# Tokens of slots 8 to 24 turned by block transposes over a DRAM exchange, y in two buffers

## Chip, cores and metric

The kernel runs on one core of one Trainium2 chip. The metric is the device time of one execution in microseconds. The kernel before took 744.62 us, the median of three runs (742.53 to 746.62).

## What is computed

Three layers follow each other. A causal attention with a cumulative bias makes x (4 batches, 576 tokens, 512 features). A mixture of 8 experts takes it: every token goes to one expert, and the expert of a token can depend on the token before it. A gated feed-forward layer with a convolution over three tokens ends the work.

```python
for s in range(S):
    e = fresh_e if s == 0 or local_gate[b, s] < 0.5 else prev_e
    h = np.maximum(x[b, s] @ w1[e], 0.0)        # 512 -> 1024
    out[b, s] = p[e] * (h @ w2[e])              # 1024 -> 512
...
h = np.maximum(x @ w_in, 0.0)
out = h * sigmoid(conv3(h)) @ w_out
```

## The kernel before

The first 200 us are the attention, the last 230 us the feed-forward layer. Between them lie the routing and the expert layers, which the change touches.

**Slots.** The 2304 tokens are sorted by expert into 25 slots of 128 tokens, so that each slot belongs to one expert. GpSimd gathers the rows of each slot from DRAM into `x_slots[:, s, :]`, one token a partition (`gather_slots`, L1176), with four semaphores that slots share in turn.

**One slot on TensorE** (`tensor_experts`, L1325). A matmul needs the feature on the partition, so each slot's x is turned: four transposes of 128x128 into the PSUM bank `x_bank` (`turn_x`, L1326; slot 0 in `turn_first_x`). VectorE moves it from there to `xs_tr` or `xs_other` in two parts, a rounded high part and the rest as low part (`move_x`, L1458). `hidden(s)` (L1352) is 24 matmuls with w1, L1365; `output(s)` (L1371) is 24 matmuls with w2, L1382. High and low parts of both operands give three matmuls where one would do. The loop L1425 issues, for each slot from 3 on: the turn of slot s + 1, hidden(s), output(s - 3).

**The turn of h** has been on VectorE from slot 3 on. `relu(s)` (L1484) writes h from PSUM to SBUF in an order by quarters. SyncE writes it to DRAM (`h_write`, L1243: one transfer of 512 KB) and reads it back (`h_read`, L1249: four transfers of 128 KB), so that what is left to do is a transpose within blocks of 32x32. VectorE does that in `h_turned` (L1466, two transposes of 128x512 at L1470), and `move_h_blocks` makes the high and low parts. The buffers for what comes back are the parts of `x_slots` that are used up.

**VectorE's list** (`vector_experts`, L1445) is, for each slot s: move_y(s - 4), move_h_blocks(s - 3), relu(s), h_turned(s - 2), move_x(s + 2).

**SyncE's list** (`sync_experts`, L1239) is, for each slot s from 3 on: the store of y of slot s - 4 to the sorted rows in DRAM, h_write(s), h_read(s). A read waits until its write has landed (h_out) and until the block transposes of two slots before have emptied its buffer (h_blocks). y has one buffer, `y_sb`, which VectorE fills in `move_y` (L1521) once the store of the slot before has landed.

**Weights.** w1 and w2 of an expert are loaded by transfers of 2 MB that ScalarE issues (`load_weights`, L890) once the matmuls of the expert two before are done. ScalarE then makes the high parts (L904), GpSimd the low parts (L914), and the matmuls wait for these with a count that depends on the slot. Partition p holds the rows p, p + 128, p + 256 and p + 384 of w1.

**Buffers.** `late` is a tile of 128x512 that the routing uses for small results; it is free after `vector_weights` (L1165).

Of the kernel before, what the change touches and what calls it, by code (L numbers as in the profile page):

```python
# [7 lines left out]
P = 128  # L8
F32 = mybir.dt.float32
# [763 lines left out]
def mixture(nc, ctx, sems, region, identity, attend, x_rows, y_sorted, w_gate, w_local, w1, w2, w_in, conv_w, w_out, out, h_turn):  # L773
    N, D = x_rows.shape
    B, S, _ = out.shape
    E, _, F = w1.shape
# [110 lines left out]

    CONSTS = 8

    def load_weights(eng, n, w, matrix):  # L890

        eng.dma_start(raw[n][w][:, :].rearrange("p (c f) -> p c f", f=(F, D)[w]),
                      matrix.rearrange("(c p) f -> p c f", p=P)).then_inc((w1_loaded, w2_loaded)[w][n], 16)

    def piece_of(n, piece):

# [62 lines left out]
    def sync_between(sp, p):  # L959

        part = p - 2
        if 0 <= part < 2 * (PIECES + 2):
            piece, quarter = part // 2, part % 4
            if part % 2:
                sp.wait_ge(first_loaded[part // 2], 16)
            n, w = piece // PIECES, piece % PIECES // 2
            matrix, width = ((w1, w2)[w][n], (F, D)[w])
            rows = (D, F)[w] // 4
            sp.dma_start(raw[n][w][:, quarter * (WE // 4):(quarter + 1) * (WE // 4)].rearrange("p (c f) -> p c f", f=width),
                         matrix[quarter * rows:(quarter + 1) * rows, :].rearrange("(c p) f -> p c f", p=P)).then_inc(first_loaded[part // 2], 16)  # L970

    def sync_route(sp):
        sp.wait_ge(logit_ready, B)
# [221 lines left out]
    h_bank, ht_bank, x_bank, y_banks = wide_bank[0], wide_bank[1], bank[0], (row_bank[0], bank[1])  # L1195
    BY_PE = 3
    BEHIND = 3
    h_swapped = [x_slots[:, 2 * n:2 * n + 2, :].rearrange("p s d -> p (s d)") for n in range(2)]
# [3 lines left out]
    HT_OTHER = 9  # L1202
    h_out, h_back, h_blocks = sem("h_out"), [sem(f"h_back{n}") for n in range(2)], sem("h_blocks")

    def h_of(s):
# [18 lines left out]
    y_ready, y_stored = sem("y_ready"), sem("y_stored")  # L1224
    y_zero, last_zeroed = sem("y_zero"), sem("last_zeroed")
    gathered = [sem(f"gathered{n}") for n in range(TB)]
    BODY = (TB - 1) * P
    LAST = (SLOTS - 1) * P

# [9 lines left out]
    def sync_experts(sp):  # L1239
        sp.wait_ge(y_zero, 1)  # L1240
        sp.dma_start(y_sorted[LAST:LAST + P, :], y_sb[:, :]).then_inc(last_zeroed, 16)

        def h_write(s):  # L1243
            n, i = s % 2, s - BY_PE
            sp.wait_ge(h_ready, 2 * s + 2)
            above(sp, h_back[n], 16 * QUARTERS * (i // 2))
            sp.dma_start(h_turn[n], h_of(s)).then_inc(h_out, 16)

        def h_read(s):  # L1249
            n, i = s % 2, s - BY_PE  # L1250
            sp.wait_ge(h_out, 16 * (i + 1))
            above(sp, h_blocks, 2 * i - 2)
            for g in range(QUARTERS):
                sp.dma_start(h_swapped[n][g * Q:(g + 1) * Q, :].rearrange("p (i c) -> p i c", i=QUARTERS),
                             h_turn[n][:, g * F // QUARTERS:(g + 1) * F // QUARTERS].rearrange("(i r) c -> r i c", r=Q))\
                    .then_inc(h_back[n], 16)

        def y_store(s):
            sp.wait_ge(y_ready, s + 1)
            sp.dma_start(y_sorted[s * P:(s + 1) * P, :], y_sb[:, :]).then_inc(y_stored, 16)  # L1260

        y_store(0)
        y_store(1)
        for s in range(BY_PE, SLOTS - 1):
            if s == 5:
                y_store(2)
            elif s >= 7:
                y_store(s - BEHIND - 1)
            h_write(s)
            h_read(s)  # L1270
        for s in range(SLOTS - 1 - BEHIND - 1, SLOTS - 1):
            y_store(s)

        for t in range(TB):
            sp.wait_ge(gathered[t], 16)
        sp.wait_ge(y_ready, SLOTS)
        sp.dma_start(y_sorted[LAST:LAST + P, :], y_sb[:, :]).then_inc(y_stored, 16)

    def scalar_experts(act):

        def slots_upto(e):
            return act.value_load(free_i[0:1, e:e + 1], min_val=1, max_val=SLOTS)

        def first_matrix(e):
            act.wait_ge(h_done, 2 * slots_upto(e - 2))
            load_weights(act, e % 2, 0, w1[e] if e < E else w_in)
# [12 lines left out]
        high_parts(act, 0, 1, 0)  # L1299
        for e in range(2, E):  # L1300
            first_matrix(e + 1)
            high_parts(act, (e + 1) % 2, (e + 1) // 2, 0)
            second_matrix(e)
            high_parts(act, e % 2, e // 2, 1)
        second_matrix(E)
        high_parts(act, 0, E // 2, 1)

    def pool_experts(pool):
# [9 lines left out]
            low_parts(pool, e, 1)  # L1318
        low_parts(pool, E, 1)

    def quarters_of_half(s, half):
        by_quarter = h_of(s).rearrange("p (g k c) -> p g k c", g=QUARTERS, k=KF)
        return by_quarter[:, :, half * HK:(half + 1) * HK, :].rearrange("p g k c -> p k g c")

    def tensor_experts(pe):  # L1325
        def turn_x(s):  # L1326

            pe.wait_ge(slot_loaded[s % GATHERS], 16 * (s // GATHERS + 1))
            above(pe, xs_ready, s)
            for kb in range(KD):  # L1330
                last = nc.tensor.transpose(x_bank[:, kb * P:(kb + 1) * P],  # L1331
                                           x_slots[:, s, kb * P:(kb + 1) * P], identity[:, :])
            last.then_inc(xs_turned, 1)

        def turn_first_x():

            pe.wait_ge(slot_loaded[0], 16)
            for kb in range(KD):
                at = kb % 2 * P
                last = nc.tensor.transpose(bank[kb // 2][:, at:at + P], x_slots[:, 0, kb * P:(kb + 1) * P], identity[:, :])  # L1340
                if kb == 1:
                    last.then_inc(half_turned, 1)
            last.then_inc(xs_turned, 1)
# [79 lines left out]
        output(1)  # L1423
        turn_h(2)
        for s in range(BY_PE, SLOTS - 1):  # L1425
            turn_x(s + 1)
            hidden(s)
            if s == 4:
                output(2)
            elif s >= 6:  # L1430
                output(s - BEHIND)
# [13 lines left out]
    def vector_experts(dve, then):  # L1445
# [187 lines left out]
    def pool_block(pool):  # L1633
# [4 lines left out]
                .then_inc(gathered[t % TB], 16)  # L1638

        pool.wait_ge(last_zeroed, 16)  # L1640
        pool.wait_ge(y_stored, 16 * (SLOTS - 1))
# [4 lines left out]
        pool.wait_ge(y_stored, 16 * SLOTS)  # L1646
        for t in range(TB, 2 * TB):
            gather(t)
        for n in range(len(h_pad)):
# [243 lines left out]
def program(nc, q, k, v, s, w_gate, w_local, w1, w2, w_in, conv_w, w_out, out):  # L1893
# [9 lines left out]
    cum_dram = dram("cum_rows", (B * H, S))  # L1903
    y_sorted = dram("y_sorted", (slots * P, D))
    h_turn = dram("h_turn", (2, P, F))

    with ExitStack() as keep:
        identity = keep.enter_context(nc.sbuf_tensor("identity", [P, P], F32))
# [6 lines left out]
        att, mix = mixture(nc, always, keep, region, identity, attend, x_rows, y_sorted,  # L1915
                           w_gate, w_local, w1, w2, w_in, conv_w, w_out, out, h_turn)
        keep.callback(region.close)
        block = keep.enter_context(nc.Block())

# [54 lines left out]
```

## Time and profile before

| | us |
|---|---|
| median of three runs | 744.62 |
| profiled execution, whole | 744.3 |
| its span | 742.6 |
| TensorE busy in the span | 720.5 |
| VectorE busy | 458.7 |
| GpSimd busy | 328.4 |
| ScalarE busy | 316.1 |

The span runs from the first instruction to the last; the whole execution is 1.7 us longer. TensorE is busy nearly all of the time, with a short dip where the routing is. Busy is not yet the bound: the chain of waits tells which work ended last at each point, and the share of an engine in it is what a shorter list on that engine can give back. Between 300 and 490 us the kernel is in the expert layers with one slot like the next.

### The profile page before, as it was taken

What the parts mean: (1) busy time and instruction counts of PE and PEld (TensorE: products, weight loads), DVE (VectorE), ACT (ScalarE), POOL (GpSimd) and SP (SyncE); (2) the same over time, 40 slices, a digit from 0 to 9 for tenths busy, and PEclk for the clock granted to TensorE, in tenths of its full rate; (3) what the DMA queues carried; (4) which work ended last, traced back from release to release, by engine and by line L of the source; (5) the groups of instructions that cost most, each with busy time, mean ns of one, the idle gap of its engine ahead of it and who ended that gap; (6) DMA issues with size and microseconds to landing.
All of it is one profiled execution on the core that took longest, in us unless ns stands there. A gap on an engine that the chain in (4) does not pass through costs nothing.

```text
span 742.6 us, 13519 instructions
## 1 busy us (share of the span) xinstructions
PE 720.5 (97%) x4227; PEld 591.8 (80%) x4227; DVE 458.7 (62%) x1088; ACT 316.1 (43%) x634; POOL 328.4 (44%) x442
## 2 busy tenths in 40 slices
PE   8999999999979599999999999999999999999998
PEld 6676767767678487888888888888899889889986
DVE  5777778778766355566575665666399445536610
ACT  5777878778430022221412223020488335436620
POOL 8759888898236334644637647240521100000000
PEclk9999999999999799999999999999999999999999
DMA  8988888784075548786768877641421110000011
GB/s 177 217 213 227 207 224 229 210 206 134 17 216 159 137 164 273 252 271 232 256 210 300 255 241 254 220 138 44 142 64 30 43 36 15 30 30 14 29 43 56
DMA packets 114966, 115.35 MB, mean 155 GB/s; under 512 B 63804, under 2 KB 84052, under 8 KB 114900
## 3 DMA queue, kind: packets, MB, share of 16 engines
q1 hardware_dynamic: 94372, 68.54, 32.5%
q10 hardware_dynamic: 17056, 34.69, 14.2%
q0 software_dynamic: 3472, 11.28, 5.6%
q8 instruction: 38, 0.62, 0.3%
q14 instruction: 28, 0.23, 0.1%
HBM read 87.14 MB, written 27.34 MB: 154 GB/s over the span
## 4 chain that ended last, share of the span: by engine, by line
PE 67%; DVE 2%; another core or an unknown queue 2%; issue 1%; DMA 1%; ACT 0%; DVEq 0%; POOLq 0%; ACTq 0%
PE wide_bank L1365 18%; PE wide_bank L1694 14%; PE row_bank L1733 13%; PE row_bank L1382 9%; PE bank L1382 9%; PE bank L1331 1%; PE bank L1663 1%; DMA x_slots<-x_rows,token_of 1%; PE wide_bank L1404 0%; PE bank L1683 0%; PE wide_bank L28 0%; PE bank L1340 0%; PE row_bank L1683 0%; DVE y_sb L1524 0%
## 5 line engine op out<-in xcount | busy, mean ns | idle before, releaser
L914 POOL TENSOR_TENSOR ring<-raw_w,ring 128x2048 fp32r<-128x2048 f32 x28 | 128.7, 4619 | 117.2 <-ACT ring L904 117.2
L904 ACT ACTIVATE ring<-raw_w 128x2048 fp32r<-128x2048 f32 x30 | 55.8, 1908 | 209.3 <-DMA raw_w<-in_moe_w_dram 174.7
L1694 PE MATMUL wide_bank<-x_tr,ring 128*128 128x288 f32 x768 | 107.7, 297 | 0.0
L1694 PEld LDWEIGHTS wide_bank<-x_tr,ring 128*128 128x128 f32 x768 | 103.2, 188 | 0.9
L1733 PE MATMUL row_bank<-ring,g_tr 128*128 128x512 f32 x432 | 100.2, 390 | 0.0
L690 ACT ACTIVATE prob<-score,row_min 128x128 f32<-128x128 f32 (+2 forms) x144 | 83.4, 580 | 38.5 <-PE turn_ps L362 25.6
L1733 PEld LDWEIGHTS row_bank<-ring,g_tr 128*128 128x128 f32 x432 | 80.4, 188 | 16.2
L1785 DVE SCALAR_TENSOR_TENSOR conv<-h_pad,conv_col,conv 128x576 f32<-128x576 f32 x64 | 52.3, 817 | 53.8 <-ACT conv L1846 52.5
L252 POOL TENSOR_SCALAR bias<-ncum_row,cum_col 128x128 f32<-128x128 f32 (+3 forms) x128 | 66.8, 532 | 36.4 <-DVE row_min L551 33.4
L551 DVE CUSTOM_DVE_ANT_0 score<-score_ps,bias 128x128 f32<-128x128 f32 (+2 forms) x144 | 69.2, 514 | 19.9 <-issue 13.6
L1365 PE MATMUL wide_bank<-ring,xs_tr 128*128 x312 | 78.0, 406 | 3.3 <-DVE xs_tr L1456 1.8
L1382 PE MATMUL row_bank<-ring,h_tr 128*128 x312 | 73.4, 390 | 0.1
L1365 PEld LDWEIGHTS wide_bank<-ring,xs_tr 128*128 128x128 f32 x312 | 59.7, 195 | 16.6 <-issue 4.1
L1382 PEld LDWEIGHTS row_bank<-ring,h_tr 128*128 128x128 f32 x312 | 58.4, 188 | 12.9 <-issue 0.9
L1365 PE MATMUL wide_bank<-ring,xs_other 128*128 x288 | 68.5, 393 | 0.0
L1365 PEld LDWEIGHTS wide_bank<-ring,xs_other 128*128 128x128 f32 x288 | 53.2, 188 | 10.6
L1636 POOL DMA_INDIRECT y_tok<-y_sorted,place_i x20 | 20.2, 1008 | 77.2 <-PE bank L1663 46.7
L362 PE MATMUL turn_ps<-identity,prob 128*128 128x128 f32 x320 | 50.1, 279 | 1.0 <-ACT rest_tr L708 0.6
L362 PEld LDWEIGHTS turn_ps<-identity,prob 128*128 128x128 f32 x320 | 36.4, 141 | 11.6 <-issue 5.0
L322 PE MATMUL score_ps<-k_tr,q_tr 64*128 64x128 f32 (+3 forms) x256 | 44.9, 469 | 0.1
L1382 PE MATMUL bank<-ring,h_tr_other 128*128 x192 | 44.8, 389 | 0.0
L1837 ACT ACTIVATE h_pad<-wide_bank 128x576 f32<-128x576 f32 x32 | 20.9, 653 | 55.7 <-PE wide_bank L1694 55.4
(254 smaller groups left out, 1127.7 us busy)
## 6 DMA issues: line engine op xcount, KB each, us to landing
raw_w<-in_moe_w_dram ACTq DMA_DIRECT2D x12, 2048.0 KB, 11.2
x_slots<-h_turn SPq DMA_DIRECT2D x84, 128.0 KB, 2.9
ncum_row<-cum_rows SPq DMA_DIRECT2D x15, 512.0 KB, 4.9
y_sorted<-y_sb SPq DMA_DIRECT2D x26, 256.0 KB, 3.0
raw_w<-in_moe_w_dram SPq DMA_DIRECT2D x12, 512.0 KB, 4.4
h_turn<-h_sb SPq DMA_DIRECT2D x11, 512.0 KB, 5.3
h_turn<-x_slots SPq DMA_DIRECT2D x10, 512.0 KB, 7.2
ncum_tail<-cum_rows SPq DMA_DIRECT2D x32, 144.0 KB, 4.4
```

Source lines behind the costliest of these rows:

```text
L252: return nc.gpsimd.tensor_scalar(out, row, col, 1.0, ALU.add, ALU.mult)
L322: nc.tensor.matmul(out[:, hh, 0:(i + 1) * P], q_tr[u][at, i * P:(i + 1) * P], k_tr[u][at, 0:(i + 1) * P], start=True, stop=True).then_inc( ...
L362: last = nc.tensor.transpose(bank[:, at + j * P:at + (j + 1) * P], prob[unit(p, n) % 4][:, j * P:(j + 1) * P], identity[:, :])
L551: nc.vector.tensor_tensor_reduce(out=o, in0=a, in1=b, scale=1.0, scalar=3.0e38, op0=ALU.add, op1=ALU.min, accum_out=row_min[:, at % 4:at % ...
L690: nc.scalar.activation(prob[at % 4][:, 0:w], score[at % 3][:, 0:w], ACT.Exp, bias=row_min[:, at % 4:at % 4 + 1], scale=-1.0, accum_out=row ...
L904: nc.scalar.activation(high, whole, ACT.Copy).then_inc(high_ready, 1)
L914: nc.gpsimd.tensor_tensor(low, whole, high.bitcast(F32), ALU.subtract).then_inc(low_ready, 1)
L1365: last = nc.tensor.matmul(h_bank[:, half, :], xs_both[s % 2][:, a, kb, :], ring[:, bass.ds(n, 1), b, at:at + FH].rearrange("p a c -> p (a ...
L1382: last = nc.tensor.matmul(y_banks[s % 2][:, :], ht_of(s)[:, a, kb, :], ring[:, bass.ds(n, 1), 2 + b, kb * D:(kb + 1) * D].rearrange("p a c ...
L1694: last = nc.tensor.matmul(wide_bank[j % 2][:, half, 0:HALF], ring[:, 0, w, col:col + P], x2_tr[:, x, kb, at:at + HALF], start=kb == 0 and ...
L1733: last = nc.tensor.matmul(row_bank[outs % 2][:, :], g_tr[:, a, kb, lo:hi], ring[:, 0, 2 + w, kb * D:(kb + 1) * D], start=kb == 0 and (a, w ...
L1785: ins = V.scalar_tensor_tensor(c[:, :], h[:, k:k + S], conv_col[:, k * KF + f:k * KF + f + 1], c[:, :], ALU.mult, ALU.add)
```

## The change

Slots 8 to 24 (`X_BY_PE = 8`) are no longer turned by TensorE. SyncE writes the gathered slot to a DRAM tensor `x_turn` (one transfer of 256 KB), six slots ahead, and reads it back in place with four transfers of 64 KB, four slots ahead. Partition 32 g + r then holds, for i from 0 to 3, the features 128 g to 128 g + 127 of token 32 i + r. VectorE transposes within blocks of 32x32 into `x_bank`, reading each fourth element, so that partition p gets the features 4 p + k for k from 0 to 3. This is an order of features other than that of four plain transposes, so w1 is loaded to match: partition p holds the rows 4 p to 4 p + 3, which lie side by side in DRAM (16 KB), and the TensorE turns of slots 0 to 7 read each fourth column. w_in is loaded as before. y alternates between `y_sb` and `y_other` (which lies in `late`) with a semaphore each. On SyncE the read of h opens the next round instead of closing its own.

```diff
-    def load_weights(eng, n, w, matrix):
+    def load_weights(eng, n, w, matrix, whole_rows=False):
+        to = raw[n][w][:, :] if whole_rows else raw[n][w][:, :].rearrange("p (c f) -> p c f", f=(F, D)[w])
+        rows = matrix.rearrange("(p c) f -> p (c f)", p=P) if whole_rows else matrix.rearrange("(c p) f -> p c f", p=P)
+        eng.dma_start(to, rows).then_inc((w1_loaded, w2_loaded)[w][n], 16)
...
+        def x_write(s):
+            n, i = s % 4, (s - X_BY_PE) // 4
+            sp.wait_ge(slot_loaded[s % GATHERS], 16 * (s // GATHERS + 1))
+            sp.dma_start(x_turn[s], x_slots[:, s, :]).then_inc(x_out[n], 16)
+
+        def x_read(s):
+            n, i = s % 4, (s - X_BY_PE) // 4
+            sp.wait_ge(x_out[n], 16 * (i + 1))
+            for g in range(QUARTERS):
+                sp.dma_start(x_slots[g * Q:(g + 1) * Q, s, :].rearrange("p (i c) -> p i c", i=QUARTERS),
+                             x_turn[s][:, g * P:(g + 1) * P].rearrange("(i r) c -> r i c", r=Q)).then_inc(x_back[n], 16)
...
+        x_write(X_BY_PE)
         for s in range(BY_PE, SLOTS - 1):
+            if s > BY_PE:
+                h_read(s - 1)
             if s == 5:
                 y_store(2)
             elif s >= 7:
                 y_store(s - BEHIND - 1)
+            if X_BY_PE <= s + 4 < SLOTS:
+                x_read(s + 4)
+            if s + 6 < SLOTS:
+                x_write(s + 6)
             h_write(s)
-            h_read(s)
+        h_read(SLOTS - 2)
...
+    def every_fourth(s, kb):
+        return x_slots[:, s, :].rearrange("p (c k) -> p k c", k=KD)[:, kb, :]
...
                 last = nc.tensor.transpose(x_bank[:, kb * P:(kb + 1) * P],
-                                           x_slots[:, s, kb * P:(kb + 1) * P], identity[:, :])
+                                           every_fourth(s, kb), identity[:, :])
...
-            turn_x(s + 1)
+            if s + 1 < X_BY_PE:
+                turn_x(s + 1)
...
+        def turn_x_blocks(s):
+            n, i = s % 4, (s - X_BY_PE) // 4
+            dve.wait_ge(x_back[n], 16 * QUARTERS * (i + 1))
+            dve.wait_ge(xs_ready, s)
+            V.transpose(x_bank[:, :].rearrange("p (k i r) -> p k i r", k=KD, i=QUARTERS),
+                        x_slots[:, s, :].rearrange("p (i c k) -> p k i c", i=QUARTERS, k=KD)).then_inc(xs_turned, 1)
...
         def move_y(s):
             dve.wait_ge(y_done, s + 1)
-            above(dve, y_stored, 16 * s)
-            V.tensor_copy(y_sb[:, :], y_banks[s % 2][:, :]).then_inc(y_ready, 1)
+            above(dve, y_stored[s % 2], 16 * (s // 2))
+            V.tensor_copy(y_both[s % 2][:, :], y_banks[s % 2][:, :]).then_inc(y_ready, 1)
...
             h_turned(s - 2)
+            if X_BY_PE <= s + 2 < SLOTS:
+                turn_x_blocks(s + 2)
             if s + 2 < SLOTS:
                 move_x(s + 2)
```

The first loads of w1 (`sync_between`, quarters of 512 KB during the attention) take every fourth row in the same way.

## Rows read from the trace of the kernel before

**Rows 1.** The page: busy us, share of the span, instructions of each engine.

```profile
PE 720.5 (97%) x4227; PEld 591.8 (80%) x4227; DVE 458.7 (62%) x1088; ACT 316.1 (43%) x634; POOL 328.4 (44%) x442
```

**Rows 2.** Busy us by engine from 300 to 490, clock, DMA share, GB/s.

```profile
300.00:490.00 190.00, 190.00 (x871) 156.97 (x870) 117.49 (x183) 44.65 (x24) 104.87 (x24) 1.00 0.74 243
```

**Rows 3.** Chain of waits in order of time: start, us, what.

```profile
303.12 0.44 PE bank L1331 x4
...
360.60 5.49 PE wide_bank L1365 x24
...
445.60 5.44 PE row_bank L1382 x24
...
485.14 0.44 PE bank L1331 x4
```

**Rows 4.** The same stretch, L1331 alone: PE busy (count), PEld busy (count).

```profile
300.00:490.00 190.00, 10.17 (x68) 8.42 (x68) 1.00 0.74 243
```

**Rows 5.** VectorE's timeline: start, us, operation, idle time before and its end.

```profile
355.37 1.31 DVE L1470 STREAM_TRANSPOSE wide_bank<-x_slots 128x512 f32<-128x512 f32 x2
360.64 0.69 DVE L1462 CAST xs_other<-bank 128x512 fp32r<-128x512 f32 x1 [3.96 <-PE bank L1331]
...
378.08 1.31 DVE L1470 STREAM_TRANSPOSE wide_bank<-x_slots 128x512 f32<-128x512 f32 x2
```

**Rows 6.** Instructions on `late`: ns min/median/max; L1167 reads in order, L1171 by steps.

```profile
L1167 DVE TENSOR_REDUCE late<-late x1: 310/310/310, 233.5 to 233.5; 128x20 f32<-128x160 f32 x1
...
L1171 DVE TENSOR_REDUCE weight<-late x1: 432/432/432, 234.9 to 234.9; 128x20 f32<-128x160 f32 x1
```

**Rows 7.** Waits of SyncE's queue, then of VectorE: us, times, longest.

```profile
SPq L1254 <- DMA h_turn<-h_sb: 55.4, 11, 8.9
SPq L1254 <- DMA h_turn<-x_slots: 54.0, 10, 8.2
...
SPq L22 <- DVE wide_bank L1470: 13.5, 16, 0.9
...
DVE y_sb L1524 <- DMA y_sorted<-y_sb: 3.6, 4, 1.7
```

**Rows 8.** SyncE's timeline: start, us, what it issues.

```profile
355.48 0.34 SPq L1247 DMA_DIRECT2D h_turn<-x_slots  x1
364.30 1.74 SPq L1254 DMA_DIRECT2D x_slots<-h_turn  x4
...
457.81 0.43 SPq L1260 DMA_DIRECT2D y_sorted<-y_sb  x1
458.50 0.34 SPq L1247 DMA_DIRECT2D h_turn<-h_sb  x1
462.14 1.74 SPq L1254 DMA_DIRECT2D x_slots<-h_turn  x4
...
469.08 0.34 SPq L1247 DMA_DIRECT2D h_turn<-x_slots  x1
471.72 1.74 SPq L1254 DMA_DIRECT2D x_slots<-h_turn  x4
```

**Rows 9.** GpSimd's timeline: the last gather of x.

```profile
249.03 0.95 POOL L1179 DMA_INDIRECT x_slots<-x_rows,token_of  x1 [0.31 <-issue]
```

**Rows 10.** Busy us by engine in a short stretch, as rows 2.

```profile
348.40:352.30 3.90, 3.90 (x21) 3.21 (x20) 2.94 (x5) 0.00 (x0) 0.00 (x0) 1.00 0.99 399
```

**Rows 11.** Timelines of ScalarE, then GpSimd: one w2 load and its parts.

```profile
417.01 0.40 ACTq L892 DMA_DIRECT2D raw_w<-in_moe_w_dram  x1
429.91 3.72 ACT L904 ACTIVATE ring<-raw_w 128x2048 fp32r<-128x2048 f32 x2 [12.60 <-DMA raw_w<-in_moe_w_dram]
...
431.90 9.18 POOL L914 TENSOR_TENSOR ring<-raw_w,ring 128x2048 fp32r<-128x2048 f32 x2 [7.14 <-ACT ring L904]
```

**Rows 12.** The page, DMA issues: w_in and h reads, KB each, us to landing.

```profile
x_slots<-h_turn SPq DMA_DIRECT2D x84, 128.0 KB, 2.9
...
raw_w<-in_moe_w_in_dram ACTq DMA_DIRECT2D x1, 2048.0 KB, 9.9
```

More of the change, by code:

```diff
@@ L770, in attention, with mixture @@
     return sync_part, pool_part, tensor_part, vector_part, scalar_part, x_stored, X_STORES, logit_ready, x_ready
-def mixture(nc, ctx, sems, region, identity, attend, x_rows, y_sorted, w_gate, w_local, w1, w2, w_in, conv_w, w_out, out, h_turn):
+def mixture(nc, ctx, sems, region, identity, attend, x_rows, y_sorted, w_gate, w_local, w1, w2, w_in, conv_w, w_out, out, h_turn, x_turn):
     N, D = x_rows.shape
@@ L888, in mixture @@
     CONSTS = 8
-    def load_weights(eng, n, w, matrix):
-        eng.dma_start(raw[n][w][:, :].rearrange("p (c f) -> p c f", f=(F, D)[w]),
-                      matrix.rearrange("(c p) f -> p c f", p=P)).then_inc((w1_loaded, w2_loaded)[w][n], 16)
+    def load_weights(eng, n, w, matrix, whole_rows=False):
+        to = raw[n][w][:, :] if whole_rows else raw[n][w][:, :].rearrange("p (c f) -> p c f", f=(F, D)[w])
+        rows = matrix.rearrange("(p c) f -> p (c f)", p=P) if whole_rows else matrix.rearrange("(c p) f -> p c f", p=P)
+        eng.dma_start(to, rows).then_inc((w1_loaded, w2_loaded)[w][n], 16)
     def piece_of(n, piece):
@@ L968, in sync_between @@
             rows = (D, F)[w] // 4
+            source = matrix[quarter * rows:(quarter + 1) * rows, :].rearrange("(c p) f -> p c f", p=P) if w else \
+                matrix.rearrange("(p c) f -> p c f", c=KD)[:, quarter:quarter + 1, :]
             sp.dma_start(raw[n][w][:, quarter * (WE // 4):(quarter + 1) * (WE // 4)].rearrange("p (c f) -> p c f", f=width),
-                         matrix[quarter * rows:(quarter + 1) * rows, :].rearrange("(c p) f -> p c f", p=P)).then_inc(first_loaded[part // 2], 16)
+                         source).then_inc(first_loaded[part // 2], 16)
     def sync_route(sp):
@@ L1197, in mixture @@
     BEHIND = 3
+    X_BY_PE = 8
     h_swapped = [x_slots[:, 2 * n:2 * n + 2, :].rearrange("p s d -> p (s d)") for n in range(2)]
@@ L1202, in mixture @@
     HT_OTHER = 9
+    x_out, x_back = [sem(f"x_out{n}") for n in range(4)], [sem(f"x_back{n}") for n in range(4)]
     h_out, h_back, h_blocks = sem("h_out"), [sem(f"h_back{n}") for n in range(2)], sem("h_blocks")
@@ L1223, in mixture @@
     h_done, h_ready, ht_turned, ht_high, ht_ready = (sem(n) for n in ("h_done", "h_ready", "ht_turned", "ht_high", "ht_ready"))
-    y_ready, y_stored = sem("y_ready"), sem("y_stored")
+    y_ready, y_stored = sem("y_ready"), [sem(f"y_stored{n}") for n in range(2)]
     y_zero, last_zeroed = sem("y_zero"), sem("last_zeroed")
     gathered = [sem(f"gathered{n}") for n in range(TB)]
+    y_other = nc.alloc_sbuf_tensor_at("y_other", [P, D], F32, offset=address(late))
+    y_both = (y_sb, y_other)
     BODY = (TB - 1) * P
@@ L1259, in y_store @@
             sp.wait_ge(y_ready, s + 1)
-            sp.dma_start(y_sorted[s * P:(s + 1) * P, :], y_sb[:, :]).then_inc(y_stored, 16)
+            sp.dma_start(y_sorted[s * P:(s + 1) * P, :], y_both[s % 2][:, :]).then_inc(y_stored[s % 2], 16)
+        def x_write(s):
[8 more added lines that the diff above has]
+                             x_turn[s][:, g * P:(g + 1) * P].rearrange("(i r) c -> r i c", r=Q)).then_inc(x_back[n], 16)
         y_store(0)
         y_store(1)
+        x_write(X_BY_PE)
         for s in range(BY_PE, SLOTS - 1):
+            if s > BY_PE:
+                h_read(s - 1)
             if s == 5:
@@ L1276, in sync_experts @@
         sp.wait_ge(y_ready, SLOTS)
-        sp.dma_start(y_sorted[LAST:LAST + P, :], y_sb[:, :]).then_inc(y_stored, 16)
+        sp.dma_start(y_sorted[LAST:LAST + P, :], y_sb[:, :]).then_inc(y_stored[0], 16)
     def scalar_experts(act):
@@ L1285, in first_matrix @@
             act.wait_ge(h_done, 2 * slots_upto(e - 2))
-            load_weights(act, e % 2, 0, w1[e] if e < E else w_in)
+            load_weights(act, e % 2, 0, w1[e] if e < E else w_in, e < E)
         def second_matrix(e):
@@ L1339, in turn_first_x @@
                 at = kb % 2 * P
-                last = nc.tensor.transpose(bank[kb // 2][:, at:at + P], x_slots[:, 0, kb * P:(kb + 1) * P], identity[:, :])
+                last = nc.tensor.transpose(bank[kb // 2][:, at:at + P], every_fourth(0, kb), identity[:, :])
                 if kb == 1:
@@ L1640, in pool_block @@
         pool.wait_ge(last_zeroed, 16)
-        pool.wait_ge(y_stored, 16 * (SLOTS - 1))
+        for n in range(2):
+            pool.wait_ge(y_stored[n], 16 * (SLOTS // 2))
         for t in range(TB):
@@ L1645, in pool_block @@
             gather(t)
-        pool.wait_ge(y_stored, 16 * SLOTS)
+        pool.wait_ge(y_stored[0], 16 * (SLOTS // 2 + 1))
         for t in range(TB, 2 * TB):
@@ L1905, in program @@
     h_turn = dram("h_turn", (2, P, F))
+    x_turn = dram("x_turn", (N // P + E - 1, P, D))
     with ExitStack() as keep:
@@ L1915, in program @@
         att, mix = mixture(nc, always, keep, region, identity, attend, x_rows, y_sorted,
-                           w_gate, w_local, w1, w2, w_in, conv_w, w_out, out, h_turn)
+                           w_gate, w_local, w1, w2, w_in, conv_w, w_out, out, h_turn, x_turn)
         keep.callback(region.close)
```

## Prediction

> **What bounds the kernel now.** I read the page first: TensorE is busy 97% of the span, VectorE 62% [rows 1]. Of the stage that the change touches, the expert layers from 300 to 490 us, the stretch view says that TensorE works 190.0 of 190 us at clock 1.00, while VectorE works 117.5 us and the DMA engines are 74% busy [rows 2]. The chain of waits in time then shows one pattern for the slots from 7 on: 5.49 us of L1365, 5.44 us of L1382, 0.44 us of L1331, with no gap [rows 3]. The L1331 pieces at 303.12 and at 485.14 are the first and last of 17, so a slot takes (485.14 - 303.12) / 16 = 11.38 us, and that is those three terms. So TensorE is the bound there, and anything taken out of its list is worth its chain time until another engine or queue needs more than what is left, 10.93 us a slot.
>
> **What the change takes from TensorE.** The turns of slots 8 to 24 are four transposes each, 17 times 4 = 68; the view of L1331 alone counts exactly 68 in this stretch [rows 4]. In the chain each group of four takes 0.44 us. 17 x 0.44 = 7.5 us goes, if nothing takes its place.
>
> **What it adds to VectorE.** One 128x512 block transpose into PSUM a slot. The same operation for h takes 0.70 us (1.31 us for two, overlapping) [rows 5]. The new one reads with a step of 16 bytes, which the transposes of h don't. Nearest rows: the reduction that reads with a step of 20 elements takes 432 ns against 310 ns for the same 160 elements in order [rows 6]: (432 - 310) / 160 = 0.76 ns more an element. Bounds 0.70 and 0.70 + 512 x 0.76 = 1.1 us; I take 1.1. It is put behind the h transposes, where VectorE now sits idle 3.96 us until TensorE has turned x [rows 5]. After the change it no longer waits there: transpose 1.1, the two moves of x 1.4, then y and h as now. VectorE does 117.5 / 190 x 11.38 = 7.0 us a slot, so 8.1 of 10.93: cost nothing. Without that cover it would be 17 x 1.1 = 19 us.
>
> **Strided turns that stay on TensorE.** Slots 0 to 7 are still turned there, 32 transposes, now reading each fourth column. No row shows TensorE with such an operand. Bounds: 0, and 128 columns x 0.76 ns = 0.1 us each by the VectorE rows, 3.1 us in all. A transpose shows in the chain with 0.11 us, a quarter of 0.44 [rows 3], because its weight load runs beside the one before, so some of a longer read is covered too; I take 1.0 us, nearer the lower end.
>
> The Trainium skill, "SBUF — State Buffer", section "Door 1: The DMA port swizzle", says that an access which goes to another 16-byte line each time pays a penalty; a 16-byte step does so on every element. The VectorE rows agree with it in kind. By it the turns of slots 0 to 7 would cost the 3.1 us, which is the third rival below.
>
> **SyncE's queue, the weak point.** Now, for each slot, it issues the h write (0.34 us), waits for it to land and for the block transposes that free the buffer, issues four reads (4 x 0.43) and the y store (0.43). The waits are 55.4 + 54.0 + 13.5 = 122.9 us over 21 slots, 5.85 each [rows 7]. Sum 0.34 + 5.85 + 1.75 + 0.43 = 8.4 us of 11.38. The change puts five more issues into each round: four reads of x and one write, 4 x 0.43 + 0.34 and the gaps = 2.1 us. So 10.5 us of 10.93. That is just below the pace of TensorE, by means. The rounds differ: beside a 2 MB weight load the h write of 355.48 is followed by its reads only at 364.30, and without one that of 469.08 already at 471.72 [rows 8]. A slow round is 8.8 + 1.75 + 0.45 + 2.1 = 13.1 us, 2.2 us late, and a quick one, 2.6 + 4.3 = 6.9 us, gives back up to 4.0. Behind a late h write waits its read, behind that the block transposes of h on VectorE, then the new turn of x and both moves, and last TensorE. This has a reserve: the write issued at 355.48 is read back at about 364.3 + 1.7 + 2.9 = 368.9 us (first read, four issues, landing [rows 12]), and VectorE turns it at 378.08 [rows 5, 8], 9 us later. Two shorter slots take 0.9 us off; VectorE's own list behind the h transposes (1.3 + 1.1 + 1.4 + 0.7 + 2.8 = 7.3 us of the 10.2 us up to TensorE's next need) adds some 2.9 us. So SyncE can be about 10 us late before TensorE notices. In the likely case the lateness swings by a few us and costs nothing.
>
> The x exchange itself is early: the write is issued six slots ahead, the read four ahead, the turn two ahead. Two slots, 21.9 us, lie between the issue of the read and its use, against landings of 3 to 9 us. All gathers of x are issued by 250 us [rows 9]; the first x write stands behind the y stores of slots 0 and 1, which come after 253 us, so it finds its tokens there.
>
> **DMA traffic and the weights.** A slot moves 190 us x 243 GB/s / 16.7 slots = 2.8 MB; x adds 0.26 MB out and 0.26 MB in, so 3.3 MB in 10.93 us, 300 GB/s. The stretch behind 348.40 moved 399 GB/s [rows 10], so it fits, with longer landings. The weights with the least to spare: the load issued at 417.01 is taken up by ScalarE at 429.91, GpSimd makes its low parts from 431.90 in 9.2 us, to 441.1, and TensorE wants them at 445.60 [rows 3, 11]. With three slots shorter by 0.44 the 4.5 us reserve becomes 3.2. 0.5 to 0.6 MB more beside a 12.9 us load is 1.5 to 2 us at 300 GB/s. It holds. The w1 loads now fetch 16 KB rows instead of 4 KB ones. The load of 417.01 has 2 KB rows and takes 12.9 us; that of w_in, the same 2 MB in 4 KB rows, takes 9.9 [rows 11, 12]. So longer rows were 3 us quicker, and I bound the step to 16 KB rows by 3 us sooner and 3 us later; the w1 loads have no less to spare than the w2 load above, so either end is worth 0.
>
> **y in two buffers.** VectorE's waits for the y store are 3.6 us over 4 places, all in its idle time [rows 7]: worth 0, and it keeps a late SyncE from stopping VectorE there. The rest of the order on SyncE is the old one, only that a read now opens the next round rather than closing its own. Cost 0.
>
> **Sum.** The profiled execution took 744.3 us, 742.6 us of span and 1.7 around it; the median of the three runs shown is 744.62, 0.3 above. 744.3 - 7.5 + 1.0 = 737.8, and 738.1 against the median.
>
> **Rivals.**
> 1. SyncE sets the pace, and the kernel is slower. For it: 10.5 of 10.93 us by means with no landing made longer, and the new issues stand right ahead of the h write in one queue. A y store right ahead of the h write goes with reads at 3.6 us (458.50 to 462.14) instead of 2.6 (469.08 to 471.72) [rows 8]; x brings twice those 256 KB, so up to 1.9 us: 12.4 us a round. It decides as soon as the lateness passes 10 us. 17 x (12.4 - 10.93) = 25 us less the 10 us reserve = 15 lost: 738.1 + 15 = 753. Against: a write that comes later behind a weight load waits less of it, and rounds without one give time back.
> 2. The same lateness, or the weights at 445.60, costs TensorE a few us in the slots where loads follow each other: 3 to 7 us lost, 741 to 745, taken as 743.
> 3. The strided turns of slots 0 to 7 cost their full 3.1 us: 740.2. Against: little of that is waited for in the first slots, where TensorE has gaps anyway.
>
> **How the numbers follow.** About 0.5% (3.7 us) is what a measurement of this kernel tells from no change: faster is below 740.9, slower above 748.3. Chances: the forecast 0.55 (of which 0.02 ends within the bound), rival 1 0.23 (0.21 slower, 0.02 same), rival 2 0.15 (0.14 same, 0.01 faster), rival 3 0.07 (0.05 faster, 0.02 same). Faster 0.53 + 0.01 + 0.05 = 0.59, same 0.20, slower 0.21. The forecast's own range is 736 to 741. The whole reaches down to 735.5 (no cost for the strided turns, a little less waiting early) and up to 753, the price of rival 1.
>
> **What would show it.** No L1331 pieces after about 291 us, and a slot of 10.93 us in the chain. VectorE's block transposes of x near 1.1 us, and the idle 3.96 us in front of the x moves gone. The turns of slots 1 to 7 at 0.44 us in the chain or more. SyncE: in each round the time between the end of the x write and the h write is what is left of its reserve; if that is zero for many slots in a row and VectorE then waits for the reads of h, rival 1 is at work. A wait of L1382 on GpSimd's low parts shows rival 2. The forecast is wrong if the slot doesn't come down to 11.0 us.

## The result, and the profile after

The changed kernel takes 767.5 us (median of 6 runs, 757.0 to 770.7) against 746.8 for the kernel before on the same chip (6 runs, 742.5 to 747.8): a ratio of 1.023, 95% interval 1.018 to 1.029. It is slower; whether by more than 2% isn't settled. The ratios here and below leave out runs over 1.5% above the quickest of their kernel (here 768.8, the profiled one, and 770.7; the four others, 757.0 to 767.8, show the loss too), so they are not quotients of the medians shown. The forecast was 738.1, the range ended at 753; the direction that came true had 0.21. The profiled execution took 768.8 us, 767.0 of it span, 24.5 more than the one of before.

The page, of after (as [rows 1]), and the stretch from 300 to 490 us (as [rows 2]):

```profile
PE 723.9 (94%) x4159; PEld 592.6 (77%) x4159; DVE 475.8 (62%) x1105; ACT 315.7 (41%) x634; POOL 326.7 (43%) x442
```

```profile
300.00:490.00 190.00, 168.79 (x707) 137.47 (x706) 119.32 (x176) 40.90 (x22) 105.22 (x23) 0.93 0.83 262
```

TensorE has the 68 instructions less (4227 to 4159) that the change takes from it, and yet is idle for 21 of the 190 us, at a clock of 0.93. TensorE's timeline of after shows where (start, us, operation, in brackets the idle time before and what ended it):

```profile
326.79 8.31 PE L1411 MATMUL bank<-ring,h_tr 128*128 x24 [3.79 <-DVE h_tr L1519]
...
352.54 5.60 PE L1411 MATMUL bank<-ring,h_tr 128*128 x24
...
363.42 5.60 PE L1411 MATMUL row_bank<-ring,h_tr 128*128 x24
...
401.50 5.60 PE L1394 MATMUL wide_bank<-ring,xs_other 128*128 x24
416.12 8.06 PE L1411 MATMUL row_bank<-ring,h_tr 128*128 x24 [9.02 <-DVE h_tr L1519]
424.02 5.60 PE L1394 MATMUL wide_bank<-ring,xs_tr 128*128 x24
...
480.28 8.36 PE L1411 MATMUL bank<-ring,h_tr_other 128*128 x24 [7.14 <-DVE h_tr_other L1519]
```

Between the waits a slot takes 363.42 - 352.54 = 10.88 us, the forecast's 10.93. The stall is elsewhere: three long waits for the turned h. After each of them the next 24 matmuls take 8.1 to 8.4 us instead of 5.6. The waits of after, by engine:

```profile
DVE wide_bank L1507 <- DMA x_slots<-h_turn: 45.7, 10, 9.5
PE row_bank L1411 <- DVE h_tr L1519: 10.3, 3, 9.0
PE bank L1411 <- DVE h_tr_other L1519: 7.1, 1, 7.1
PE bank L1411 <- DVE h_tr L1519: 3.8, 1, 3.8
```

```profile
SPq L1261 <- DMA h_turn<-h_sb: 76.7, 11, 10.9
SPq L1261 <- DMA h_turn<-x_slots: 51.4, 10, 9.0
...
SPq L22 <- DVE wide_bank L1507: 1.7, 2, 0.9
```

TensorE waits 10.3 + 7.1 + 3.8 = 21.2 us for VectorE, and VectorE 45.7 us for the reads of h, a wait that the kernel before doesn't have. Behind that stands SyncE. One of its rounds, as [rows 8]:

```profile
387.24 1.08 SPq L1254 DMA_DIRECT2D h_turn<-h_sb  x1
399.33 1.92 SPq L1261 DMA_DIRECT2D x_slots<-h_turn  x4
401.30 0.53 SPq L1267 DMA_DIRECT2D y_sorted<-y_other  x1
401.87 1.89 SPq L1278 DMA_DIRECT2D x_slots<-x_turn  x4
403.80 0.44 SPq L1272 DMA_DIRECT2D x_turn<-x_slots  x1
404.34 0.44 SPq L1254 DMA_DIRECT2D h_turn<-x_slots  x1
413.35 1.77 SPq L1261 DMA_DIRECT2D x_slots<-h_turn  x4
```

Write, 12.1 us until its reads go out, then issue after issue with no gap up to the next write at 404.34: this round took 17.1 us. The x write ends at 404.24 and the h write starts 0.1 us later: nothing is left of SyncE's spare time, the sign that the prediction named for its first rival. VectorE's timeline tells how late that write is. Its h was ready when this relu ended, at 386.81:

```profile
385.53 1.28 DVE L1533 TENSOR_SCALAR x_slots<-wide_bank 128x512 f32<-128x512 f32 x2
```

So SyncE is 17.5 us late with it (slot 13). For slots 5 to 18 of after the same gap is 5.6 to 19.4 us. In the kernel before it is under 0.05 us for 18 of the 21 slots: there SyncE stands waiting for h. Over the h writes of slots 4 to 18 (283.87 to 469.36) the mean round is 185.49 / 14 = 13.25 us; in the kernel before it is (435.01 - 280.05) / 14 = 11.07. The mean time from an h write to its first read rose from 6.99 to 7.82 us, the rest of the round from 4.1 to 5.4 (the 4.1 have in them SyncE's wait for the next h, the 5.4 almost none).

### The profile page after: what moved, and what is told of

It reads as the page before. It is cut to its first block, busy times and chain, and to the rows that moved or that the text cites. A ratio compares the mean times of both kernels' runs of the same rounds, so it can differ in the third digit from the quotient of the medians.

```text
span 767.0 us, 13484 instructions
## 1 busy us (share of the span) xinstructions
PE 723.9 (94%) x4159; PEld 592.6 (77%) x4159; DVE 475.8 (62%) x1105; ACT 315.7 (41%) x634; POOL 326.7 (43%) x442
## 4 chain that ended last, share of the span: by engine, by line
PE 48%; DMA 14%; SPq 5%; DVE 3%; issue 3%; ACT 0%; DVEq 0%; POOLq 0%; ACTq 0%
PE wide_bank L1734 13%; PE row_bank L1773 13%; PE wide_bank L1394 8%; DMA h_turn<-h_sb 7%; PE row_bank L1411 6%; PE bank L1411 5%; DMA x_slots<-h_turn 4%; DMA h_turn<-x_slots 3%; SPq L1278 2%; SPq L1261 2%; PE bank L1703 1%; PE wide_bank L1433 1%; SPq L1272 0%; DMA x_slots<-x_rows,token_of 0%; DVE bank L1500 0%
## 5 line engine op out<-in xcount | busy, mean ns | idle before, releaser
L1411 PE MATMUL row_bank<-ring,h_tr 128*128 x312 | 78.7, 405 | 17.1 <-DVE h_tr L1519 10.3
L1411 PEld LDWEIGHTS row_bank<-ring,h_tr 128*128 128x128 f32 x312 | 60.4, 195 | 33.3 <-issue 21.1
L1394 PE MATMUL wide_bank<-ring,xs_tr 128*128 x312 | 76.3, 401 | 4.8 <-issue 4.0
L1394 PEld LDWEIGHTS wide_bank<-ring,xs_tr 128*128 128x128 f32 x312 | 59.8, 193 | 17.7 <-issue 5.3
L1507 DVE STREAM_TRANSPOSE wide_bank<-x_slots 128x512 f32<-128x512 f32 x42 | 27.6, 703 | 45.7 <-DMA x_slots<-h_turn 45.7
L1411 PE MATMUL bank<-ring,h_tr_other 128*128 x192 | 47.6, 406 | 7.1 <-DVE h_tr_other L1519 7.1
L1411 PEld LDWEIGHTS bank<-ring,h_tr_other 128*128 128x128 f32 x192 | 37.9, 198 | 15.7 <-issue 7.6
L362 PEld LDWEIGHTS turn_ps<-identity,prob 128*128 128x128 f32 x320 | 36.4, 141 | 11.3 <-issue 5.9
## 6 DMA issues: line engine op xcount, KB each, us to landing
raw_w<-in_moe_w_dram ACTq DMA_DIRECT2D x12, 2048.0 KB, 11.3
```

What stands on the lines that cost most here:

```text
L362: last = nc.tensor.transpose(bank[:, at + j * P:at + (j + 1) * P], prob[unit(p, n) % 4][:, j * P:(j + 1) * P], identity[:, :])
L1394: last = nc.tensor.matmul(h_bank[:, half, :], xs_both[s % 2][:, a, kb, :], ring[:, bass.ds(n, 1), b, at:at + FH].rearrange("p a c -> p (a ...
L1411: last = nc.tensor.matmul(y_banks[s % 2][:, :], ht_of(s)[:, a, kb, :], ring[:, bass.ds(n, 1), 2 + b, kb * D:(kb + 1) * D].rearrange("p a c ...
L1507: V.transpose(ht_bank[:, half, :].rearrange("p (k i r) -> p k i r", k=HK, i=QUARTERS), h_swapped[s % 2].rearrange("p (i k c) -> p k i c", ...
```

## The experiments

My theory when they began: SyncE's round is longer than TensorE's period, because the x issues stand ahead of the h write and their data with them. The main rival: the w1 loads in 16 KB rows crowd the h writes out. "Round" below is the mean of slots 4 to 18 as above, "waits" TensorE's waits for the turned h in the profiled execution. Ratios are to the kernel before on the same chip.

| kernel | us | ratio | 95% interval | round | waits |
|---|---|---|---|---|---|
| before | 746.8 | | | 11.07 | 0 |
| after | 767.5 | 1.023 | 1.018 to 1.029 | 13.25 | 21.2 |
| e1_no_exchange | 748.2 | 1.001 | 0.998 to 1.005 | 11.65 | 0.5 |
| e2_w1_4k | 770.3 | 1.024 | 1.013 to 1.035 | 13.62 | 18.5 |
| e3_x_in_wait | 738.8 | 0.988 | 0.983 to 0.994 | 11.14 | 1.3 |
| e4_both | 742.6 | 0.995 | 0.992 to 0.998 | 11.35 | 1.1 |
| e5_issue_only | 755.5 | 1.013 | 1.005 to 1.020 | 12.36 | 12.1 |
| e6_writes_ahead | 757.8 | 1.013 | 1.007 to 1.019 | 12.41 | 13.7 |
| e7_reads_ahead | 761.6 | 1.017 | 1.010 to 1.024 | 12.90 | 17.7 |
| e8_exchange_only | 746.7 | 0.997 | 0.994 to 1.000 | 11.37 | 0 |
| e9_y_in_wait | 741.7 | 0.989 | 0.986 to 0.993 | 11.11 | 1.1 |
| e10_one_y | 764.4 | 1.018 | 1.012 to 1.023 | 12.26 | 18.6 |
| e11_two_small | 743.9 | 0.994 | 0.991 to 0.997 | 11.72 | 3.1 |
| e12_before_small | 760.1 | 1.014 | 1.013 to 1.016 | 11.75 | 6.2 |

**e1: TensorE turns all slots, the reads of x are gone.**

```diff
-    X_BY_PE = 8
+    X_BY_PE = SLOTS
...
-        x_write(X_BY_PE)
```

> The whole change except the exchange of x: TensorE turns all 25 slots (with the strided reads), w1 comes in 16 KB rows, y has two buffers, SyncE's order is the new one. Theory 1 (SyncE's round with the x transfers in it is what costs, because the landing of the h write gets longer and its reads come late): 746 to 750 us, at most 3 us over the kernel before, for 25 strided turns. Theory 2 (the 16 KB rows hurt by themselves, with or without x on the queue): 755 us or more, h writes landing in over 8 us beside w1 loads. Theory 3 (strided turns on TensorE are dear): the four transposes show over 0.6 us in the chain instead of 0.48, and the time is above 751.

The edit does less than the expectation says. The loop's `if s + 6 < SLOTS: x_write(s + 6)` doesn't ask for `X_BY_PE`, so 16 x writes still go out, each ahead of an h write; only the reads of x and VectorE's turn are gone:

```profile
x_turn<-x_slots SPq DMA_DIRECT2D x16, 256.0 KB, 7.6
```

It is level with the kernel before: 16 KB rows, strided turns on TensorE, the second y buffer, SyncE's order and even the x writes ahead of the h writes together cost nothing that can be measured, as long as TensorE needs 11.38 us a slot. What loses is the reads of x, or the shorter period of TensorE, or both; e1 doesn't part them, e8 and e6 do in part. The h writes did land late here too (8.5 us from write to reads; VectorE waited 24.5 us for the reads of h), but within the reserve.

**e2: w1 (and w_in) loaded in two transfers with no row over 4 KB.** w2 is loaded as before; the wait for w1 counts both transfers.

```diff
-        eng.dma_start(to, rows).then_inc((w1_loaded, w2_loaded)[w][n], 16)
...
+        rows = matrix.rearrange("(p a b) f -> p a b f" if whole_rows else "(a b p) f -> p a b f", a=2, b=2)
+        for k in range(2):
+            eng.dma_start(raw[n][w][:, :].rearrange("p (a b f) -> p a b f", a=2, b=2)[:, :, k, :], rows[:, :, k, :]).then_inc(w1_loaded[n], 16)
```

> The change with w1 (and w_in) loaded in two transfers of every other chunk, so that no row is longer than 4 KB. Theory A (two DMA queues take turns packet by packet, so the 512 byte packets of x that stand ahead of the h write wait behind 16 KB packets of w1; at 284 to 290 us in the changed kernel both queues moved 9 to 27 packets a us): the h write that follows a w1 load lands in 6 to 9 us instead of 11 to 12, and the time falls by 8 to 20 us to 748 to 760. Theory B (the round of SyncE is too long whatever the rows): under 4 us gained, 764 to 768.

As slow as after, so the 16 KB rows are not the cause. They do change how the queues share (last section), only not the time.

**e3: the x issues moved behind the h write, into the wait for its landing.**

```diff
+            h_write(s)
             if X_BY_PE <= s + 4 < SLOTS:
                 x_read(s + 4)
             if s + 6 < SLOTS:
                 x_write(s + 6)
-            h_write(s)
```

> The change with one thing moved: in each round SyncE issues the five transfers of x behind the h write, in the time in which it waits for this to land, instead of ahead of it. 16 KB rows kept. Theory B (issue time of 2.1 us a round and 512 KB ahead of the h write in its queue): rounds fall from 13.3 us to under 11 us, TensorE's waits for h go, 740 to 745 us. Theory A (16 KB packets of w1 starve the queue): the reads of h then stand behind the x packets beside a w1 load, and at least half of the loss stays: 753 to 765.

One line moved, and the loss turns into a gain of 1.2%: this version beats both kernels, and its time is the one forecast for the change. Its stretch from 300 to 480 us, columns as [rows 2]:

```profile
300.00:480.00 180.00, 178.74 (x789) 147.79 (x788) 134.22 (x198) 40.94 (x22) 103.82 (x23) 1.00 0.93 299
```

The same traffic runs at 299 GB/s, the 300 of the prediction, with TensorE at clock 1.00. SyncE's timeline of e3 shows the x issues inside the wait:

```profile
391.61 0.38 SPq L1254 DMA_DIRECT2D h_turn<-h_sb  x1
392.03 2.16 SPq L1278 DMA_DIRECT2D x_slots<-x_turn  x4
394.24 0.47 SPq L1272 DMA_DIRECT2D x_turn<-x_slots  x1
401.37 2.81 SPq L1261 DMA_DIRECT2D x_slots<-h_turn  x4
404.23 0.44 SPq L1267 DMA_DIRECT2D y_sorted<-y_other  x1
404.77 0.43 SPq L1254 DMA_DIRECT2D h_turn<-x_slots  x1
```

The time from the h write to its reads is longer than in after (9.8 us here, 8.41 on average against 7.82), but the 2.6 us of issues lie within it. Even so this kernel stands at the edge. Its chain of waits in time goes through SyncE alone for many slots:

```profile
294.76 10.50 DMA h_turn<-x_slots
...
305.62 0.71 SPq L1261
...
307.37 3.87 DMA h_turn<-h_sb
...
313.99 9.68 DMA h_turn<-x_slots
...
326.75 8.88 DMA h_turn<-h_sb
```

where in the kernel before it was TensorE without a gap [rows 3]. A round of 11.14 us against a period of 10.88 loses 14 x 0.26 = 3.6 us of the reserve, and TensorE waits 1.3 us.

**e4: e2 and e3 together.** Its edit is the sum of the two diffs.

> Both edits: no row longer than 4 KB, and the x transfers issued in the wait for the h write. If the cause is complete with these two, no wait of the output matmuls for h is left and the kernel shows the 7.5 us that was forecast, plus up to 2 us for the strided turns: 738 to 743 us. If DMA traffic as such (3.3 MB a slot) is the bound, it stays above 748.

It gains too, less than e3 (0.995 against 0.988). Why it is behind e3 was not settled; its profiled span, 738.0 us, is that of e3, 737.9, and the two intervals overlap.

**e5: e3, with five transfers of 8 KB ahead of each h write.** They stand for the number of issues without their data. Behind the reads of h SyncE also waits for them, where they have long been issued.

```diff
+                if s - 1 < SLOTS - 4:
+                    sp.wait_ge(last_zeroed, 16 + 80 * (s - BY_PE))
...
+            if s < SLOTS - 4:
+                for n in range(5):
+                    sp.dma_start(x_turn[SLOTS][n * 16:n * 16 + 16, 0:P], identity[0:16, :]).then_inc(last_zeroed, 16)
             h_write(s)
```

> The kernel with the x transfers in the wait (738.8 us) and, ahead of each h write, five small transfers of 8 KB from a constant to a scratch row, which nothing reads: issue time of some 2 us with next to no data. Theory I (what cost was time on SyncE outside of the landing wait): the round grows by 2 us to over 12.5 us, TensorE waits for h again, 752 to 768 us. Theory D (what cost were the 512 KB of x ahead of the h write in its queue): under 744 us.

The issues alone cost 1.0126 / 0.9882, 2.5% or 18 us, over e3 (losses over e3 are taken from the ratios in this way, since e3 and e5 ran beside different runs of before; the medians differ by 16.7). The time from the h write to its reads is even shorter (6.80 us), while the rest of the round grows from 2.7 to 5.6 us, so here it is the time on the queue that counts.

**e6 and e7: e3, with the x write, or the x reads, ahead of the h write again.**

```diff
+            if s + 6 < SLOTS:
+                x_write(s + 6)
             h_write(s)
             if X_BY_PE <= s + 4 < SLOTS:
                 x_read(s + 4)
-            if s + 6 < SLOTS:
-                x_write(s + 6)
```

```diff
-            h_write(s)
             if X_BY_PE <= s + 4 < SLOTS:
                 x_read(s + 4)
+            h_write(s)
```

> Only the x write (one issue, 256 KB) is put back ahead of the h write; the four x reads stay in the wait. Theory I: 0.4 us of issue time more outside of the wait, 739 to 745 us. Theory D: half of the data is ahead again, about half of the loss, 750 to 758 us.

> Only the four x reads (1.8 us of issue, 256 KB in 512 byte packets) are put back ahead of the h write; the x write stays in the wait. Theory I: most of the loss comes back, 752 to 766 us. Theory D: the same half as with the writes ahead, 750 to 758 us.

Both lose. In e6 a single issue of 0.44 us costs 19 us: of the 1.27 us that the round grows, 0.90 lie between the h write and its reads (9.31 us instead of 8.41). My reading that only the number of issues matters fell here. That the 256 KB ahead hold up the h write fits e6, but no run shows it alone: in e7, with the 256 KB of the x reads ahead, the time is 8.07, less than in e3, and it is the rest of the round that grows, from 2.7 to 4.8 us. Beside e1, which has the same x write ahead of the h write, e6 shows what a shorter period does: at 11.38 us a slot the round of 11.65 costs TensorE 0.5 us of waits, at 10.88 that of 12.41 costs 13.7. (e6 has the x reads too, in the wait.)

**e8: the exchange in the wait, but TensorE still turns all slots.** TensorE's turns of slots 8 to 24 wait for the reads of x. VectorE's block transposes of x are left out, so the tokens of slots 8 to 24 are mixed.

```diff
-            if s + 1 < X_BY_PE:
-                turn_x(s + 1)
+            turn_x(s + 1)
...
-            if X_BY_PE <= s + 2 < SLOTS:
-                turn_x_blocks(s + 2)
```

> The exchange in the wait as in the 738.8 us kernel, but TensorE still turns all slots, from what was read back, and VectorE's block transposes of x are left out, so the tokens of slots 8 to 24 are mixed up and the output is not the reference's. If the gain over the kernel before is TensorE's 17 x 0.44 us and the traffic costs nothing, 746 to 749 us. If the traffic costs something that the shorter slots hid, over 750.

All the traffic and none of the benefit: level with before. So the added 0.5 MB a slot costs nothing, and e3 gains 0.997 - 0.988 = 0.9%, 6.6 us, over e8, by TensorE's shorter list. The forecast for that term was 7.5.

**e9: e3, with the y store in the wait too.**

```diff
+            h_write(s)
             if s == 5:
                 y_store(2)
             elif s >= 7:
                 y_store(s - BEHIND - 1)
-            h_write(s)
```

> The kernel with the x transfers in the wait, and the y store moved in there too, behind the h write. By the count of SyncE's round (11.1 us now against the 10.9 of TensorE) it takes 0.5 us of issue time from ahead of the h write, so the round follows TensorE with some reserve left. TensorE is the bound already, so the time should stay within 2 us of 738.8. If it is clearly faster, the first version still lost time to SyncE; if slower, the y data behind the h write delay the reads of h.

As e3, and so is its round (11.11 us against 11.14): the issue that left the rest of the round came back between the h write and its reads, 8.84 us instead of 8.41. So it doesn't show what a shorter round would bring.

**e10: e3 with one y buffer.**

```diff
-    y_both = (y_sb, y_other)
+    y_both = (y_sb, y_sb)
...
-            above(dve, y_stored[s % 2], 16 * (s // 2))
+            if s:
+                dve.wait_ge(y_stored[(s - 1) % 2], 16 * ((s - 1) // 2 + 1))
```

> The kernel with the x transfers in the wait, but with one y buffer as before the change: VectorE copies y of a slot only when the store of the slot before has landed. If two buffers are worth nothing, as forecast, 738 to 740 us. If a SyncE that is some us late now stops VectorE in the copy of y, 743 us or more with waits of the y copy on its store of over 10 us in all.

The whole gain and more is gone: 3.0%, 22 us, over e3. VectorE's waits and timeline in e10, then TensorE's:

```profile
DVE y_sb L1562 <- DMA y_sorted<-y_sb: 47.4, 7, 9.3
```

```profile
326.47 0.69 DVE L1562 COPY y_sb<-row_bank 128x512 f32<-128x512 f32 x1 [9.31 <-DMA y_sorted<-y_sb]
```

```profile
328.75 7.75 PE L1411 MATMUL bank<-ring,h_tr 128*128 x24 [5.19 <-DVE h_tr L1519]
```

The copy of y stands first in VectorE's list of a slot. With one buffer it waits for the store of the slot before, which a late SyncE has just issued; then the parts of h come late at once, and TensorE waits. The kernel before had this wait for 3.6 us [rows 7], in idle time.

**e11: as e5, with two small transfers.** Its edit against e5, the count in the wait for them (32 for 80) apart:

```diff
-                for n in range(5):
+                for n in range(2):
```

> Two small transfers of 8 KB ahead of each h write instead of five (755.5 us): 0.8 us of issue time. If the loss grows from a point on, as the reserve of some 10 us says, the round is near 11.6 us, 14 rounds bring SyncE 14 x 0.7 = 10 us late, and at most 4 us are lost: 738 to 743. If the loss is in proportion to the issue time, two fifths of the 17 us: 745 to 747.

Two issues cost 0.6%, 4 us, where five cost 18: less than in proportion (7), as a reserve would have it, but 743.9 lies between the two expectations, and the intervals are too wide to tell it from a straight line by this pair alone.

**e12: the kernel before, with the five small transfers ahead of each h write.**

```diff
+            if BY_PE < s < SLOTS - 3:
+                sp.wait_ge(last_zeroed, 16 + 80 * (s - BY_PE))
+            if s < SLOTS - 4:
+                for n in range(5):
+                    sp.dma_start(h_turn[2][n * 16:n * 16 + 16, 0:P], identity[0:16, :]).then_inc(last_zeroed, 16)
             h_write(s)
```

> The kernel before, with five transfers of 8 KB issued on SyncE ahead of each h write up to slot 20, and waited for with it. Every other part is the kernel before's. Theory (what counts is SyncE's round against TensorE's period): the kernel before has a period of 11.4 us on TensorE and a round of at most 11.1 us in slots 4 to 18, part of it SyncE waiting for what it is to send; five issues of 0.4 us make it 11.4 to 13 us, so the loss is that of the round over 11.4: 0 to 10 us, smaller than the 16 us that the same five transfers cost where the period was 10.9 (738.8 to 755.5). Rival (every us of issue time ahead of the h write is lost time by itself, whatever the period): the same 16 us or more, about 763.

It lost 1.4%, 10.7 us: just above the theory's end, well below the rival's 16 and the 18 of e5. What I left out was its single y buffer:

```profile
DVE y_sb L1529 <- DMA y_sorted<-y_sb: 15.5, 6, 4.8
...
PE bank L1387 <- DVE h_tr L1487: 3.1, 1, 3.1
PE bank L1387 <- DVE h_tr_other L1487: 2.8, 1, 2.8
```

VectorE waited 15.5 us for y stores where it was 3.6 [rows 7], so the reserve was smaller than I had taken for it.

## Why the prediction was wrong

The stage's sum can be made from the profile of after. In TensorE's list the expert stage lost 7.5 us, as forecast. It gained 21.2 us of waits and (8.31 + 8.06 + 8.36) - 3 x 5.60 = 7.9 us of slow matmuls behind them. -7.5 + 21.2 + 7.9 = 21.6; measured from the start of hidden(2) (254.03 us before, 258.32 after) to that of hidden(24) (496.48 and 521.28), the stage grew by 262.96 - 242.45 = 20.5. Another 4.3 us had been lost ahead of hidden(2); its start lies anywhere from 248.4 to 257.1 us in the profiled executions of e1 to e4, so I put it down to no edit. No run was made for it.

**TensorE's list, -7.5: right.** A slot takes 10.88 us between the waits, and e3 against e8 gives 6.6 us of time.

**VectorE, 0: right.** VectorE's timeline of after:

```profile
305.87 1.32 DVE L1507 STREAM_TRANSPOSE wide_bank<-x_slots 128x512 f32<-128x512 f32 x2 [4.45 <-DMA x_slots<-h_turn]
307.09 1.10 DVE L1500 STREAM_TRANSPOSE bank<-x_slots 128x512 f32<-128x512 f32 x1
308.23 0.69 DVE L1492 CAST xs_tr<-bank 128x512 fp32r<-128x512 f32 x1
```

1.10 us, the 1.1 of the prediction, and the move of x follows with no wait for a turn. The 4.45 us idle ahead of it are a wait for h, the new one.

**Strided turns, +1.0: too high.** Four of them take 0.47 to 0.48 us in the chain, not 0.44: 0.3 us for seven slots.

```profile
230.10 0.47 PE bank L1360 x4
```

The rule of the Trainium skill ("SBUF — State Buffer", "Door 1: The DMA port swizzle") therefore shows on VectorE (1.10 against 0.70 us for the same shape) and nearly not on TensorE; the third rival fell.

**DMA traffic and weights, 0: right.** e8 (0.997) and e3's 299 GB/s show it. The 16 KB rows are worth 0 in time (e1, e2 against after, e4 against e3), as forecast. The second rival's late weights: none in after.

**SyncE's queue: the step that failed.** "So 10.5 us of 10.93. That is just below the pace of TensorE, by means" and "the lateness swings by a few us and costs nothing". The round came to 13.25. Three things were mis-sized. First, 8.4 us was made of means over all 21 slots, the quick last ones with them. From slot 4 to 18 the kernel before takes 6.99 us from write to read, not 5.85 + 0.34; with 1.74 + 0.43 + 2.1 behind it that makes 11.3 us, over the 10.93 already. Second, the time from write to reads grew by another 0.8 us with 512 KB of x right ahead of the h write; I had this in the rival, up to 1.9, but not in the forecast. (That it comes from these 512 KB stays open: see e6 and e7.) Third, the issues took 5.4 us a round, not 4.3: in the round shown above four reads take 1.89 to 1.92 instead of 1.74, and those at 415.68 took 3.81. 11.3 + 0.8 + 1.1 = 13.2. The quick rounds were to pay the slow ones back, but only 4 of the 15 rounds of before in these slots go from write to read in under 6 us.

**The reserve of 10 us: about right, by a rough sum.** Lateness at slot 18 is 14 x (round - 10.88), and what TensorE did not wait of it is the reserve: after 33.2 - 21.2 = 12.0, e7 28.3 - 17.7 = 10.6, e6 21.4 - 13.7 = 7.7, e5 20.7 - 12.1 = 8.6, e11 11.8 - 3.1 = 8.7. So 8 to 12 us. The sum leaves out the slow matmuls, which hold TensorE back as well, and goes by means: in e3, e4 and e9 it gives 2.1 to 5.5, since a single late slot made TensorE wait there. Read directly from one slot it is less than 10, too: slot 12 of after is written 12.05 us late (387.24) and read 12.09 us later, 3.3 more than the 8.8 of a slow round before, and TensorE waited 9.02 of these 15.3 us (416.12), which leaves 6.3.

**"y in two buffers: worth 0": wrong.** By the same sum e10 has 19.3 - 18.6 = 0.7 us of reserve, and e12, against its period of 11.38, 5.2 - 6.2 = -1.0. A reserve below zero can't be, so the sum is rough here as well, but both runs with one buffer have nearly none: most of the reserve of which I wrote is there because y has two buffers. With SyncE on time a second buffer has nothing to give, as the kernel before shows (3.6 us of waits for the y store on VectorE, none on TensorE); once SyncE is late it is worth 22 us. The prediction even named the mechanism and then priced it at 0, since it priced the edit against a SyncE on time.

**Rival 1 is what happened, at 753 instead of 767.** Its lateness was 17 x (12.4 - 10.93) = 25 us, less 10; measured it was 33.2 less 12.0. And no term stood for the clock. The granted clock in stretches of after, the first the one ahead of the longest wait, the second and third the wait and the matmuls behind it:

```profile
401.00:407.00 6.00, 6.00 (x27) 4.70 (x26) 0.00 (x0) 0.00 (x0) 6.00 (x2) 1.00 1.00 335
407.00:416.00 9.00, 0.10 (x1) 0.00 (x0) 5.73 (x9) 3.71 (x2) 5.59 (x2) 0.71 1.03 343
416.00:424.00 8.00, 7.88 (x24) 6.28 (x25) 4.90 (x8) 3.72 (x2) 7.42 (x3) 0.68 0.94 300
```

A granted clock of 1.00 is 2.4 GHz, and means of 0.71 and 0.68 are stretches spent partly at 1.2 GHz. A wait of 3.8 to 9 us is followed by 2.5 to 2.8 us of slow matmuls, on top of its own length; waits of 1.0 us and less are not (341.53 us in after, 5.73 us for 24).

The chance of 0.23 for it was too low: the prediction saw that 10.5 of 10.93 left 4% and that a slow round took 13.1. With both ends known, the likelier case was the one in which a queue at 96% by means doesn't keep up.

## What to carry to other kernels

New issues on an in-order queue go behind the transfer whose landing the queue waits for next, not ahead of it: inside that wait they were free (e8, e3), ahead of it they cost 27 us (1.0234 against 0.9882). Before a queue is called fast enough, take its round over the slots in which it is slowest, with every issue and the data ahead of the awaited transfer, and compare that with the new, shorter period. An extra buffer that is worth nothing while all are on time may be the whole reserve once one is late, and each wait of several us on TensorE costs some 2.5 us more in slow matmuls behind it.

## What the runs showed of the hardware

Two queues that share the DMA engines seem to take turns by packet, not by byte. In after, from 284 to 290 us, a w1 load in 16 KB rows (q10) and what SyncE has issued (q1) are both under way: reads of x, an x write and, from 283.87, an h write.

```profile
q10 hardware_dynamic: 109, 1.79, 94.1%
q1 hardware_dynamic: 93, 0.05, 3.1%
```

The columns are packets, MB and share: nearly as many packets each, but 1.79 MB against 0.05. The 93 packets are of some 540 bytes, the size of the rows that the reads of x fetch (512 bytes), so nothing of the h write had moved by 290; it is read back only at 295.45. With rows of 4 KB (e2, same stretch, its h write issued at 279.96) it is:

```profile
q10 hardware_dynamic: 341, 1.27, 55.5%
q1 hardware_dynamic: 426, 0.84, 36.7%
```

That is what the Trainium skill states ("DMA: Bandwidth & Descriptors", "Queues, rings and completion order": turns by packet), and these two stretches agree, if the packets that the profile counts are those of the page. In the kernel before, another h write, issued at 344.13 beside a load in 4 KB rows, had no packet at all from 344.4 to 348.2 us, while q10 had 229; that doesn't fit with turns by packet, and it stays open what held it.
